# The inversion of 16 by 16 triangular blocks, from two 8 by 8 blocks and a join

## The diff under test

Two blocks of 8 on the diagonal of each block of 16 are inverted together in 7 steps, where before 15 steps inverted the 16 by 16 block. Then a joining block is made: the off-diagonal 8 by 8 block of the result is minus the product of the first inverse, the off-diagonal block of `la` and the second inverse, as two products of 512 elements, each with a reduction. The first of the two results is written over `la`'s off-diagonal block. `la` and `lw` get a 17th row, so that a view with a step of 136 elements reaches both blocks; the scratch grows from 225 to 512 elements. All the transfers and the initial identity name rows 0 to 15 of the two tiles and are otherwise as they were (their hunks are cut). Around `y_in`, the split is 4 steps before it and 3 steps and the join behind it (5 and 10 before).

```diff
@@ -87,10 +87,11 @@
         sn = sb("sn", [P, PR, D])
 
         yn = sb("yn", [P, 2 * H, D])
-        la = sb("la", [P, SUB, SUB])
-        lw = sb("lw", [P, SUB, SUB])
-
-        lp = u0[:].rearrange("p i e -> p (i e)")[:, 0:(SUB - 1) * (SUB - 1)]
+
+        la = sb("la", [P, SUB + 1, SUB])
+        lw = sb("lw", [P, SUB + 1, SUB])
+
+        lp = u0[:].rearrange("p i e -> p (i e)")[:, 0:8 * 8 * 8]
         mask = sb("cmask", [P, C])
         mask16 = sb("cmask16", [P, 2, SUB])
         sign = sb("csign", [P, 2])
...
@@ -153,7 +154,7 @@
                                                    sem("lt_out"))
         z_out, ub_out, st_out, pm_out, y_out = sem("z_out"), sem("ub_out"), sem("st_out"), sem("pm_out"), sem("y_out")
         y1_out, t32_out, x32_out, spread_out = sem("y1_out"), sem("t32_out"), sem("x32_out"), sem("spread_out")
-        NSOLVE = 2 * (SUB - 1) + 1
+        NSOLVE = 2 * 7 + 4 + 1
         solve = sem("solve")
         l_stored, a_loaded, w_stored, w_loaded = sem("l_stored"), sem("a_loaded"), sem("w_stored"), sem("w_loaded")
         init, zeroed, padded = sem("init"), sem("zeroed"), sem("padded")
...
@@ -994,26 +995,45 @@
                 nc.vector.tensor_tensor(lt[:, ty].rearrange("p o q t -> p (o q) t"), cols(product_bank(p, ty), C), masks,
                                         ALU.mult).then_inc(lt_out, 1)
 
+            eights = lambda x: x[:].rearrange("p s t -> p (s t)").rearrange("p (b r) -> p b r", b=2)[:, :, 0:P].rearrange(
+                "p b (t x) -> p b t x", x=SUB)[:, :, :, 0:8]
+            cube = lp.rearrange("p (r x t) -> p r x t", r=8, x=8)
+            CUBE = [P, 8, 8, 8]
+
             def invert(p, steps):
+
                 at = p * NSOLVE
+                w8, a8 = eights(lw), eights(la)
                 for i in steps:
-                    s = SUB - 2 - i
-                    m = SUB - 1 - s
-                    prod = lp[:, 0:m * m].rearrange("p (x t) -> p x t", x=m)
+                    s, m = 6 - i, i + 1
+                    prod = lp[:, 0:2 * m * m].rearrange("p (b x t) -> p b x t", b=2, x=m)
                     if i == 0:
                         dve.wait_ge(a_loaded, 16 * p + 16)
                         if p:
                             dve.wait_ge(w_stored, 16 * p)
                     if at + 2 * i:
                         dve.wait_ge(solve, at + 2 * i)
-                    nc.vector.tensor_tensor(prod, lw[:, s + 1:, s + 1:].rearrange("p t x -> p x t"),
-                                            la[:, s, s + 1:].unsqueeze(1).broadcast_to([P, m, m]),
+                    nc.vector.tensor_tensor(prod, w8[:, :, s + 1:, s + 1:].rearrange("p b t x -> p b x t"),
+                                            a8[:, :, s, s + 1:].unsqueeze(2).broadcast_to([P, 2, m, m]),
                                             ALU.mult).then_inc(solve, 1)
                     dve.wait_ge(solve, at + 2 * i + 1)
-                    nc.vector.tensor_reduce(lw[:, s, s + 1:], prod, AX.X, ALU.add, negate=True).then_inc(solve, 1)
-                if steps[-1] == SUB - 2:
-                    dve.wait_ge(solve, at + NSOLVE - 1)
-                    nc.vector.tensor_copy(la[:].rearrange("p s t -> p t s"), lw[:]).then_inc(solve, 1)
+                    nc.vector.tensor_reduce(w8[:, :, s, s + 1:], prod, AX.X, ALU.add, negate=True).then_inc(solve, 1)
+
+            def invert_join(p):
+                at = p * NSOLVE + 14
+                dve.wait_ge(solve, at)
+                nc.vector.tensor_tensor(cube, lw[:, 8:SUB, 8:].rearrange("p t x -> p x t").unsqueeze(1).broadcast_to(CUBE),
+                                        la[:, 0:8, 8:].unsqueeze(2).broadcast_to(CUBE), ALU.mult).then_inc(solve, 1)
+                dve.wait_ge(solve, at + 1)
+                nc.vector.tensor_reduce(la[:, 0:8, 8:], cube, AX.X, ALU.add).then_inc(solve, 1)
+                dve.wait_ge(solve, at + 2)
+                nc.vector.tensor_tensor(cube, lw[:, 0:8, 0:8].unsqueeze(2).broadcast_to(CUBE),
+                                        la[:, 0:8, 8:].rearrange("p q x -> p x q").unsqueeze(1).broadcast_to(CUBE),
+                                        ALU.mult).then_inc(solve, 1)
+                dve.wait_ge(solve, at + 3)
+                nc.vector.tensor_reduce(lw[:, 0:8, 8:], cube, AX.X, ALU.add, negate=True).then_inc(solve, 1)
+                dve.wait_ge(solve, at + 4)
+                nc.vector.tensor_copy(la[:, 0:SUB].rearrange("p s t -> p t s"), lw[:, 0:SUB]).then_inc(solve, 1)
 
             by = lambda x, z: x[:].rearrange("p (y m) (x z t) -> p y m x z t", y=2, z=2, t=SUB)[:, :, :, :, z, :]
 
...
@@ -1081,7 +1101,8 @@
             l_in(0, 0)
             l_in(0, 1)
             spreads(0)
-            invert(0, range(SUB - 1))
+            invert(0, range(7))
+            invert_join(0)
             scan(1)
             rec(1, 0)
             join_y1(0)
...
@@ -1119,10 +1140,11 @@
                 if n == 0:
                     spreads(1)
                 if more:
-                    invert(p, range(0, 5))
+                    invert(p, range(0, 4))
                 y_in(n)
                 if more:
-                    invert(p, range(5, SUB - 1))
+                    invert(p, range(4, 7))
+                    invert_join(p)
                 x_low(n)
                 if more:
                     leaky(dve, n, 0)
```

More of the change, by code:

```diff
@@ L353, in to_blocks @@
                     sp.wait_ge(t_stored, 16 * p)
-                sp.dma_start(la[:].rearrange("p s t -> p (s t)"),
+                sp.dma_start(la[:, 0:SUB].rearrange("p s t -> p (s t)"),
                              ld_dram.rearrange("j y q s t -> (j y q) (s t)")).then_inc(a_loaded, 16)
@@ L364, in from_blocks @@
                 sp.dma_start(td_dram.rearrange("j y q s t -> (j y q) (s t)"),
-                             la[:].rearrange("p s t -> p (s t)")).then_inc(t_stored, 16)
+                             la[:, 0:SUB].rearrange("p s t -> p (s t)")).then_inc(t_stored, 16)
                 sp.dma_start(wd_dram.rearrange("j y q s t -> (j y q) (s t)"),
-                             lw[:].rearrange("p s t -> p (s t)")).then_inc(w_stored, 16)
+                             lw[:, 0:SUB].rearrange("p s t -> p (s t)")).then_inc(w_stored, 16)
                 if p:
@@ L423, in _ @@
             make(nc.gpsimd.memset(lw[:], 0.0))
-            make(nc.gpsimd.affine_select(out=lw[:], in_=lw[:], compare_op=ALU.not_equal, fill=1.0, base=0,
+            make(nc.gpsimd.affine_select(out=lw[:, 0:SUB], in_=lw[:, 0:SUB], compare_op=ALU.not_equal, fill=1.0, base=0,
                                          pattern=[[-1, SUB], [1, SUB]], channel_multiplier=0))
```

## What the kernel has to compute

```python
for t in range(S):
    y[:, :, t] = np.einsum('bhd,bhde->bhe', rt, state)
    Sa = np.einsum('bhde,bhe->bhd', state, at)
    state_decay = state * wt[:, :, None, :] - np.einsum('bhd,bhe->bhde', Sa, bt)
    state = state_decay + np.einsum('bhd,bhe->bhde', vt, kt)
...
h = x @ w_in; x = np.maximum(0.01 * h, h) @ w_out
...
out[mask] = gate_w[mask, None] * (np.maximum(x[mask] @ w1[e], 0) @ w2[e])
```

## Where the time went without the edit

| what | before |
|---|---|
| median of 3 runs (1200.62 to 1211.15) | 1209.9 us |
| profiled execution, its time and its span | 1203.28 us, 1201.6 us |
| busy: TensorE, VectorE, ScalarE, GpSimd | 1116.7, 681.9, 385.4, 226.5 us |
| granted TensorE clock, mean of the span | 0.95 |
| granted TensorE clock, 36 to 48, 48 to 57, 57 to 72 us | 0.81, 0.65, 0.50 |
| transposed inverses stored to DRAM by the first inversion, issue to landing | 4.0 us |
| TensorE's waits for the low half of x (L1070) | 1.2 us, 2 times |

### Its profile

How to read it: one execution, slowest core, us unless ns; L and a number is a source line. 1 busy time by engine, 2 the same in 40 slices (tenths; PEclk the granted TensorE clock), 3 DMA queues, 4 the chain that set the end, 5 groups by cost and what they waited for, 6 DMA issues and landing times. The chain is left out here.

```text
span 1201.6 us, 43917 instructions
## 1 busy us (share of the span) xinstructions
PE 1116.7 (93%) x19715; PEld 889.9 (74%) x19715; DVE 681.9 (57%) x1118; ACT 385.4 (32%) x598; POOL 226.5 (19%) x241
## 2 busy tenths in 40 slices
PE   3489999999999999999999999999679999999996
PEld 3478999998999999899999898888654444444443
DVE  5657657676767576666766675532254444444441
ACT  1323232333424243333333142332203333333331
POOL 6073111111111030211111110000011222222221
PEclk8658999999999999999999999998869999999998
DMA  8532323232424041322323220206590000111100
GB/s 160 131 48 47 48 57 48 54 54 45 62 40 68 8 82 24 64 42 57 51 54 54 45 41 8 56 3 258 142 345 19 26 31 32 34 34 34 34 26 5
DMA packets 107440, 74.20 MB, mean 62 GB/s; under 512 B 76526, under 2 KB 97009, under 8 KB 107250
## 3 DMA queue, kind: packets, MB, share of 16 engines
q0 software_dynamic: 11136, 32.13, 14.4%
q1 hardware_dynamic: 90370, 33.87, 11.6%
q10 hardware_dynamic: 5744, 5.35, 1.7%
HBM read 58.73 MB, written 13.24 MB: 60 GB/s over the span
## 5 line engine op out<-in xcount | busy, mean ns | idle before, releaser
L322 DVE SCALAR_TENSOR_TENSOR hraw<-hraw 128x512 f32<-128x512 f32 x96 | 66.3, 691 | 157.7 <-ACT hraw L290 157.7
L290 ACT COPY hraw<-cps 128x512 f32<-128x512 f32 x96 | 56.2, 585 | 274.6 <-PE cps L226 274.6
L1784 PE MATMUL ey_ps<-w,ehT 128*64 x448 | 126.9, 437 | 2.1 <-DVE ew2b L1870 2.1
L237 PE MATMUL cps<-wout_high,hT_high 128*128 128x320 f32 x384 | 128.5, 335 | 0.1
L1786 PE MATMUL ey_ps<-ew2b,ehT 128*64 128x320 f32 x448 | 126.9, 437 | 0.0
L237 PE MATMUL cps<-wout_high,hT_low 128*128 128x320 f32 x384 | 118.6, 309 | 0.0
L237 PE MATMUL cps<-wout_low,hT_high 128*128 128x320 f32 x384 | 118.6, 309 | 0.0
L222 PE MATMUL cps<-xT_high,win_high 128*128 128x256 f32 x384 | 111.3, 290 | 3.1 <-ACT hraw L290 1.4
L1784 PEld LDWEIGHTS ey_ps<-w,ehT 128*64 128x64 f32 x448 | 61.9, 138 | 67.9 <-issue 19.6
L222 PE MATMUL cps<-xT_high,win_low 128*128 128x256 f32 x384 | 108.6, 283 | 0.0
L222 PE MATMUL cps<-xT_low,win_high 128*128 128x256 f32 x384 | 108.4, 282 | 0.0
(11 more groups left out here) (233 smaller groups left out, 2411.5 us busy)
## 6 DMA issues: line engine op xcount, KB each, us to landing
w<-in_moe_w SPq DMA_DIRECT2D x8, 1280.0 KB, 14.2
w<-in_moe_w SPq DMA_DIRECT2D x8, 1024.0 KB, 13.3
wa<-in_w POOLq DMA_DIRECT2D x12, 320.0 KB, 7.9
wa<-in_a POOLq DMA_DIRECT2D x12, 320.0 KB, 8.1
bk<-in_b POOLq DMA_DIRECT2D x24, 160.0 KB, 4.8
bk<-in_k POOLq DMA_DIRECT2D x24, 160.0 KB, 5.1
rv<-in_r POOLq DMA_DIRECT2D x24, 160.0 KB, 4.4
rv<-in_v POOLq DMA_DIRECT2D x24, 160.0 KB, 5.1
```

Source lines behind the costliest of these rows:

```text
L237: mm = nc.tensor.matmul(ps[:, OO + s, 0:DM], hT[y][:, i % 2, h, s * P:s * P + P], wout[x][:, 2 * i + h, :], start=(i == 0 and h == 0 and ( ...
L290: nc.scalar.copy(hraw[:, i % 2], ps[:, HH:HH + 2, 0:2 * P]).then_inc(h_raw, 1)
L322: nc.vector.scalar_tensor_tensor(out=hraw[:, i % 2], in0=h, scalar=SLOPE, in1=h, op0=ALU.mult, op1=ALU.max).then_inc(h_leaky, 1)
L1784: nc.tensor.matmul(y_ps[halves[0], s % 2, 0:DM], hT[:, half, f, 0:HT], wt["w2"][:, bass.ds(e, 1), half * 4 + f, :], start=first, stop=last)
```

## Expected

The prediction took TensorE to bound the loop and the first inversion to stand alone on the path. Terms of 1.2 and 0.6 us gave 1.8, from 1209.9 to about 1208; allowing for run spread, 1206.5 us, range 1199 to 1212.

## Measured

Run time went down by 0.53%.

The kernel took 1199.86 us (median of 21 runs, 1195.51 to 1206.08) against 1207.15 us before (21 runs beside them, 1198.99 to 1212.27): a ratio of 0.9947, with a 95% interval of 0.993 to 0.9964. That is about 6.4 us. The profiled execution took 1195.54 us, with a span of 1193.8 (before 1203.28 and 1201.6), so the two traces differ by 7.8 us, near the difference of the medians.

A forecast was written before the change was run, and what follows sets the result against it.

The forecast's parts named there:

- The inversion's own length: On VectorE, each of twelve inversions takes 7.2 to 7.5 us instead of 9.42, saving some 24 us of VectorE.
- The start: Before TensorE's first join, the first inversion ends about 2 us earlier; part is lost at the store, 1.2 us counted.
- The low half of x: The second inversion ends just ahead of the low half that TensorE waited 1.2 us for in all; 0.6 us counted.
- The loop: Between 140 and 760 us, eleven inversions lie beside a full TensorE; ending them earlier is worth almost nothing.
- The rival on the slow side: Join's four-dimensional patterns at half rate: inversion 11 us, first join 1.6 us later, about 1213 us; no separate chance given.

## Afterwards

### Why the prediction was right on the direction and wrong on where the time comes from

**The inversion's own length.** Forecast: 7.2 to 7.5 us in place of 9.42, and some 24 us less of VectorE. Measured: 7.31 us in the first chunk, with 512-element products of 1.01 us and reductions of 0.69 us, and 20.8 us less of VectorE (681.9 to 661.1; the forecast counted the gaps between instructions too). Right.

**The start.** Forecast: of 2 us that the first inversion ends earlier, 1.2 us reach the end, since the store behind it falls deeper into the weight loads. Wrong in size. The store was issued at 45.73 instead of 47.76 us, but landed after 6.5 instead of 4.0 us, and TensorE's first join started at 56.96 instead of 56.78 us. In the traces of six kernels with this first inversion it started at 56.28 to 58.77 us. With the new inversion in the first chunk alone the kernel took 1206.58 us, a ratio of 0.999 (0.9961 to 1.002). The mechanism of the loss had been named; it took all of the 2 us, and no gain from the start is seen.

**The low half of x.** Forecast: 0.6 us, as the second inversion ends ahead of the operation that TensorE waited for, 1.2 us in all. The wait did go from TensorE's waits, but two thirds of it (0.81 us) lay at the last of the inversions and not at the second, where it was 0.38 us. It is no main term: with the operation that makes this low half put behind 1.4 us of extra products in each chunk, and the inverses as early as after the change, the ratio stayed at 0.9952 (0.9922 to 0.9982).

**The loop.** Forecast: eleven of twelve inversions lie beside a TensorE that is busy 610.21 of 620 us, so an earlier end is worth almost nothing. This is the step that failed. The gain, a ratio of 0.9947 or 6.4 us, was made there: 7.8 us of the loop in the two traces, all of their difference. A busy share of 98% hid 10 us of idle time, and beside it a clock that was not always full, which a busy share does not show: a matmul at half clock counts as busy.

**The main cause.** The gain comes from the eleven inversions in the loop: with the old inversion put back in these alone it was gone (0.999). What in them gives it is shown only in part. It is not that VectorE has less to do: with the same amount of extra work put behind the point where the inverses are handed over, the ratio stayed at 0.9951 or 0.9952. The first suspect is the time of that handing over, about 1.7 us earlier in each chunk (9.65 instead of 11.37 us after the start of the chunk's outputs). With one more product ahead of it, and the low half of x moved up so that it was not late, the kernel took 1208.21 us, a ratio of 1.0006 (0.998 to 1.0031), and with the inversion as long as before and the same split 1.0025 (1.000 to 1.0051): the gain gone both times. But a third kernel speaks against it. With `y_in`, the product that takes over a chunk's outputs, ahead of the whole inversion, the inverses were handed over as late as before (11.30 us), and the ratio was still 0.9954 (0.9926 to 0.9982). There `y_in` was never held up, while before and after the change it was, by some 0.7 us in two chunks. So either the handing over is not the cause, or that kernel won back by the prompt `y_in` what it lost by the late inverses. No run separates these two, and the cause within the loop stays open.

**What may carry it.** GpSimd issues the large loads of later chunks only when the inverses' round trip through DRAM has ended. With these loads alone held back by 2.2 us the ratio was 0.9973 (0.9947 to 0.9998), about half of the gain lost, though the interval reaches from none of it to nearly all. In every trace with late loads, TensorE's last join is broken by stops of 0.3 to 0.8 us in which nothing visible is awaited (0.7 to 3.2 us in sum), and with early ones the sum is 0 to 0.25 us. But before the change the sum is only 0.7 us, and the kernel with `y_in` first kept the gain with 1.3 us, so these stops are at most a small part. That TensorE lacks its next instructions there, which travel on the same DMA engines, fits the 16 KB pieces of the instruction queues, but was not shown. Waits for the blocks themselves were small, 0.45 us before the change in the loop and none after. The clock is about a third: over 75 and 21 executions the time lost to it fell by 2.6 us (about 1.2 to 4.1) out of 7.9, the rest being time that the clock does not account for. In the two traces alone it looks like more, four dips to half clock before against none in the same stretch after. Why there are fewer stays open. The dips come only in the stretch of small matmuls, 13 of the 24 in nine traces within 3 us of a stop of 0.8 to 1.8 us, and one kernel as fast as after had three of them in its trace, another one.

**The rival on the slow side.** The four-dimensional patterns of the join were said to be able to run at half the rate taken. They ran at 1.01 us a product, within the forecast of 0.9 to 1.1.

**The sum.** 1206.5 us was forecast from a median of 1209.9 us of three runs, with 1.8 us of gain and the rest for the spread of those runs. The measured 1199.86 us lies at the low end of the range of 1199 to 1212. The direction and the class (within 1%) came true, but by the width of the range and not by the reasoning: the 1.8 us of reasoned gain was a third to a quarter of what was measured, and neither of its two terms was where the gain came from. The 1.5 us taken off for the spread of three runs went the right way: over 21 runs the kernel before has a median of 1207.15 us.

### What to carry to other kernels

A stretch at 98% busy still holds idle time and half-clock time; add up both by chunk, from the start of one landmark to the next, before calling an earlier end worthless: here 2 us on an engine with time to spare went with 7 us of loop time on a full one. When a helper engine's result goes through DRAM and back, ask also which other transfers wait for its return: here loads for later chunks were held by a wait on the round trip. When two experiments point to a cause, check it against every other run too: here one kernel had the suspected lateness and kept the gain. A count of rare events from one trace of each kernel, as of the clock's dips, can mislead; by the mean clock of all executions their share was a third, not three quarters. And an earlier store into busy DMA engines may land no earlier at all (2.0 us given, 2.5 us taken back).

### What the runs showed of the hardware

A 128 KB store took 5.4 to 7.7 us to land among weight loads in six traces, 4.0 us when issued 2.0 us later, and 1.7 us in the loop. TensorE stopped for 0.4 to 0.8 us in the middle of a group of equal matmuls, at the same matmul (28 of 64) in four kernels whose large loads were late, and not in the kernel after. The granted clock fell to half for about 3.5 us at a time, 1.7 us lost each, in one to four of ten chunks of one program, with no stop of TensorE right ahead of it in three of five cases, and the times of one kernel spread over 10 to 17 us.
